# Routing tokens group by group while the attention stage still runs, in a kernel that chains linear attention, a mixture of experts and a gated feed-forward

## The chip, the cores and the metric

The kernel runs on one core of a Trainium2 chip. The metric is the device time of one execution in microseconds (us): the median over several runs. Lower is better.

## The reference, cut to what matters

```python
for t in range(S):                                   # attention: 4 batches, 8 heads, 768 steps, head size 48
    state = alpha[:, :, t, :, None] * state + np.einsum('bhd,bhe->bhde', k[:, :, t], v[:, :, t])
    y[:, :, t] = np.einsum('bhd,bhde->bhe', q[:, :, t], state)
...
logits = x @ w_gate                                  # x: 3072 tokens of 384, 8 experts of 384 x 1024 x 384
e_idx = np.argmax(logits, axis=1)
...
for e in range(E):
    mask = e_idx == e
    h = np.maximum(x[mask] @ w1[e], 0.0)
    out[mask] = gate_w[mask, None] * eom[mask, e, None] * (h @ w2[e])
...
a = x @ w1; b = x @ w2                               # the feed-forward, on all tokens
return ((a * b @ w3) @ w_out)
```

## The kernel before, in words

Everything is float32. Large products are split into a rounded high part and a low part (`HI`, `LO`), and `split_product` multiplies three pairs of them for each block of 128.

**Attention** works on 24 units of 128 tokens. For each unit VectorE (DVE) makes the scaled keys and queries (`prepare`: two scans, `behind` and `before`, and the products `khat` and `qhat`), TensorE (PE) the scores, ScalarE (ACT) copies them to SBUF, GpSimd (POOL) masks them (`affine_select`, two a unit), PE multiplies by the values, and DVE updates the state (`update`). Two units later PE has the gate logits (`gate`), and DVE copies them (`keep_logits`). In units 5 to 22 POOL also subtracts a third of a weight piece (`third_of_piece`). The attention outputs stay in `x_all`.

**Routing** (the first gap) begins when the last unit's logits are there. DVE finds each token's expert, PE counts tokens with two matmuls (`ps_count`), DVE turns counts into row numbers: every expert's rows begin at a tile of 128, so the numbers need the totals of all experts. POOL then scatters the 24 units to the DRAM tensor `sorted_x` by 24 indirect DMAs, and ACT loads the first tile (`load_x`). `sorted_x` was filled with zeros by four large DMAs during attention (`fill_with_zeros`), since the rest of an expert's last tile is read too. While the scatter runs, PE multiplies the feed-forward's w3 by w_out: eight products of 24 matmuls (`w3_product`), seven in this gap and one after the first tile's first product. The last routing tables (`tile_code`, `expert_end`) and the token weights are computed by DVE in the same gap.

**Expert tiles**: 31 tiles, each a transpose (`turn_x`), a first product, a transpose (`turn_h`) and a second product, in a loop. POOL loads the next expert's weights in pieces; expert 1 starts after the scatter.

**The second gap**: the last tile is stored, POOL gathers four units from `sorted_y`, DVE scales them (`scale`), PE transposes them (`turn_group`), and the feed-forward runs in 6 groups (`group`).

Every engine has its own program, in the order in which it is written, and an instruction waits for semaphores at its head; what stands behind it on that engine waits too. DMAs are issued from the SP, ACT and POOL queues.

## Time and profile before

| what | value |
|---|---|
| runs | 847.09 us median of 3 (845.69 to 850.36) |
| the profiled execution's own time | 847.13 us |
| its span, first to last instruction | 845.4 us |
| TensorE clock granted, mean of full speed | 0.979 |
| PE busy | 801.2 us (95%) |
| DVE busy | 341.4 us (40%) |
| POOL busy | 273.6 us (32%) |
| ACT busy | 227.5 us (27%) |

The busy times are of the whole span, and the stages differ much: the attention ends at 167.5 us, the first expert tile starts at 217.1, and the feed-forward's first product at 536.3. Times below are from the span's start.

### The profile page before, as it was taken

How to read it: one execution, taken by the hardware profiler on the slowest of the kernel's cores; microseconds unless marked ns; L12 is line 12 of the kernel's file. 1: busy time of each engine (PE TensorE's matmuls, PEld its weight loads, DVE VectorE, ACT ScalarE, POOL GpSimd, SP SyncE). 2: the span in 40 equal slices, each digit the busy share in tenths (PEclk: the TensorE clock that was granted, in tenths of full speed). 3: DMA queues.
4: the chain of work that ended last, by engine and by line, in shares of the span. 5: the costliest groups of instructions: out<-in, count | busy, mean ns of one | idle time of the engine just before them, and what ended most of it. 6: DMA issues, size and time to landing. Idle time of an engine off the chain costs nothing.

```text
span 845.4 us, 13807 instructions
## 1 busy us (share of the span) xinstructions
PE 801.2 (95%) x4671; PEld 708.4 (84%) x4672; DVE 341.4 (40%) x550; ACT 227.5 (27%) x428; POOL 273.6 (32%) x201
## 2 busy tenths in 40 slices
PE   5999999886799999999999996799999999999998
PEld 4999999886699999999999995688888888888886
DVE  7899999572122222222222220331333313233130
ACT  2443343332122222222222221221222212223130
POOL 3366666247612534762626610210100101000000
PEclk9999999989799999999999998799999999999999
DMA  5777987656833748784947810210000101000000
GB/s 178 245 243 242 314 311 256 215 183 214 246 127 121 261 143 286 254 273 145 293 151 249 254 37 23 71 37 38 26 26 25 37 37 38 25 12 0 37 1 38
DMA packets 46513, 120.74 MB, mean 143 GB/s; under 512 B 4752, under 2 KB 19856, under 8 KB 46480
## 3 DMA queue, kind: packets, MB, share of 16 engines
q1 hardware_dynamic: 18000, 54.62, 20.1%
q0 software_dynamic: 13664, 39.33, 14.1%
q10 hardware_dynamic: 14816, 26.35, 9.2%
q8 instruction: 21, 0.34, 0.2%
q14 instruction: 12, 0.10, 0.0%
HBM read 68.57 MB, written 21.82 MB: 107 GB/s over the span
## 4 chain that ended last, share of the span: by engine, by line
PE 90%; POOL 3%; issue 3%; DVE 2%; DMA 1%; ACT 1%; POOLq 0%; ACTq 0%; DVEq 0%
PE bank L456 67%; PE bank L403 5%; PE bank L386 3%; PE bank L507 3%; PE bank L405 3%; PE bank L423 3%; POOL sorted_x L349 2%; PE bank L415 2%; PE bank L391 2%; PE bank L481 1%; PE bank L432 1%; PE bank L551 1%; DMA xd<-sorted_y,slot 0%; DMA sorted_x<-x_all,slot 0%; POOL xd L370 0%
## 5 line engine op out<-in xcount | busy, mean ns | idle before, releaser
L456 PE MATMUL bank<-xdt,wt 128*128 128x512 f32 x864 | 200.8, 393 | 1.5 <-DVE xdt L965 1.5
L456 PEld LDWEIGHTS bank<-xdt,wt 128*128 128x128 f32 x864 | 163.3, 190 | 36.2 <-issue 1.9
L456 PE MATMUL bank<-wt,ht_r 128*128 x744 | 139.1, 342 | 2.4 <-DVE ht_r L834 2.4
L456 PE MATMUL bank<-wt,xt_r 128*128 x558 | 136.8, 399 | 2.0 <-DVE xt_r L929 1.4
L456 PEld LDWEIGHTS bank<-wt,ht_r 128*128 128x128 f32 x744 | 130.1, 190 | 2.8 <-issue 2.6
L313 POOL TENSOR_TENSOR wt<-stage,wt 128x1536 fp32r<-128x1536 f32 x32 | 112.2, 3506 | 50.9 <-DMA wt<-stage 50.6
L456 PEld LDWEIGHTS bank<-wt,xt_r 128*128 128x128 f32 x558 | 103.5, 190 | 23.4 <-issue 2.6
L456 PE MATMUL bank<-c_r,wp 128*128 128x512 f32 x432 | 101.4, 395 | 0.0
L456 PEld LDWEIGHTS bank<-c_r,wp 128*128 128x128 f32 x432 | 81.4, 188 | 19.0
L834 DVE TENSOR_TENSOR ht_r<-bank,ht_r 128x512 fp32r<-128x512 f32 x62 | 40.0, 687 | 127.4 <-ACT ht_r L647 127.4
L370 POOL DMA_INDIRECT xd<-sorted_y,slot x24 | 24.4, 1015 | 201.1 <-PE bank L551 111.9
L977 DVE TENSOR_TENSOR c_sb<-bank,a_sb 128x512 f32<-128x512 f32 x48 | 33.2, 692 | 132.5 <-PE bank L456 131.9
L329 POOL TENSOR_SCALAR_AFFINE_SELECT att<-att 128x512 f32<-128x512 f32 x48 | 44.2, 944 | 68.8 <-ACT att L603 68.8
L741 ACT CAST c_r<-c_sb 128x512 fp32r<-128x512 f32 x48 | 29.8, 621 | 111.8 <-DVE c_sb L977 111.8
L285 POOL DMA_DIRECT2D wt<-stage x36 | 24.6, 686 | 93.3 <-PE bank L456 80.3
L403 PE MATMUL bank<-v_nat,att 128*128 128x48 f32 x384 | 54.4, 264 | 0.0
L929 DVE TENSOR_TENSOR xt_r<-bank,xt_r 128x384 fp32r<-128x384 f32 x31 | 17.3, 558 | 86.6 <-ACT xt_r L688 86.6
L403 PEld LDWEIGHTS bank<-v_nat,att 128*128 128x128 f32 x384 | 51.0, 193 | 0.0
L980 DVE TENSOR_TENSOR c_r<-c_sb,c_r 128x512 fp32r<-128x512 f32 x48 | 33.2, 693 | 33.3 <-ACT c_r L741 33.3
L698 ACT COPY yn<-bank 128x384 f32<-128x384 f32 x31 | 14.9, 480 | 104.5 <-PE bank L456 104.5
L405 PE MATMUL bank<-carried,qhat 128*128 128x96 f32 x192 | 41.0, 295 | 0.0
L688 ACT CAST xt_r<-bank 128x384 fp32r<-128x384 f32 x31 | 14.9, 480 | 96.0 <-PE bank L481 96.0
(109 smaller groups left out, 881.5 us busy)
## 6 DMA issues: line engine op xcount, KB each, us to landing
wt<-stage POOLq DMA_DIRECT2D x36, 768.0 KB, 6.1
stage<-in_stream SPq DMA_DIRECT2D x32, 768.0 KB, 5.0
qk_t<-in_qk SPq DMA_DIRECT2D x24, 512.0 KB, 5.7
al_t<-in_alpha SPq DMA_DIRECT2D x24, 258.5 KB, 3.3
sorted_x<-zero_row ACTq DMA_DIRECT2D x4, 1536.0 KB, 11.6
xn<-sorted_x ACTq DMA_DIRECT2D x31, 192.0 KB, 2.4
sorted_y<-yn ACTq DMA_DIRECT2D x31, 192.0 KB, 1.9
v_nat<-in_v SPq DMA_DIRECT2D x24, 192.0 KB, 3.0
```

Source lines behind the costliest of these rows:

```text
L313: g.tensor_tensor(dst[LO], src, f32(dst[HI]), ALU.subtract).then_inc(weights, 1)
L329: g.affine_select(out=att[:, i % 2, r, :, :], in_=att[:, i % 2, r, :, :], compare_op=ALU.is_ge, fill=0.0, base=0, pattern=[[0, NP], [1, P] ...
L386: last = t.matmul(ps_s[r][:, p * P:(p + 1) * P], lhsT=khat[half, i % 2, p * P:(p + 1) * P], rhs=qhat[half, i % 3, p * P:(p + 1) * P], star ...
L403: t.matmul(ps_y[:, at_:at_ + D], lhsT=att[:, i % 2, r, p, :], rhs=v_nat[:, i % VD, 2 * p + r, :], start=r == 0, stop=r == 0, skip_group_ch ...
L405: last = t.matmul(ps_y[:, p * 2 * D:(p + 1) * 2 * D], lhsT=qhat[:, i % 3, p * P:(p + 1) * P], rhs=carried[:, i % 3, p, :], start=False, st ...
L423: last = t.matmul(ps_v[:, p * 2 * D:(p + 1) * 2 * D], lhsT=khn[:, p * P:(p + 1) * P], rhs=v_nat[:, i % VD, 2 * p:2 * p + 2, :].rearrange(" ...
L456: last = t.matmul(dst, lhsT=left(l, c), rhs=right(r, c), start=c == 0 and (l, r) == (HI, HI), stop=c == blocks - 1 and l == LO)
L507: last = t.transpose(ps_t[f // 4][:, f % 4 * P:(f % 4 + 1) * P], hn[:, f * P:(f + 1) * P], ident[:])
L741: s.copy(c_r[:, HI, f, :], c_sb[:, f % 2, :]).then_inc(c_high, 1)
L834: d.tensor_tensor(ht_r[:, n, LO, 4 * m:4 * m + 4, :].rearrange("p c t -> p (c t)"), banks[m][:, :], f32(ht_r[:, n, HI, 4 * m:4 * m + 4, :] ...
L977: d.tensor_tensor(c_sb[:, f % 2, :], ps_ab[f % 2 * 2 + 1][:, :], a_sb[:, f % 2, :], ALU.mult).then_inc(c_made, 1)
L980: d.tensor_tensor(c_r[:, LO, f, :], c_sb[:, f % 2, :], f32(c_r[:, HI, f, :]), ALU.subtract).then_inc(c_low, 1)
```

## The change

- Units are routed in nine groups: three of four units, then six of two. When a group's logits are complete, DVE finds its experts (`choose`) and adds up running counts (`upto`); PE ranks the group with two small matmuls (`rank_group`); DVE makes its row numbers (`assign`); POOL scatters its units, at most two in each later unit of the attention (`scatter`). ACT takes over the copy of logits, one for each group (`take_logits`).
- Every expert has a region of 3200 rows of its own in `sorted_x`, so that a row number needs only the counts so far. Tiles are found in it by a table `row_code`, from which ACT loads a register for each tile.
- The four zero fills are gone. SP writes 128 rows of zeros behind each expert's last token, at rows that it loads from `free_row`: expert 0's before the first tile is loaded, seven others after. SP, no longer ACT, loads the first tile. SP's loads of expert weights (`load_stage`) now stand behind these.
- Of the eight w3 products three stand in the first gap, one after the first tile's first product, one between the last tile's transpose and its second product, two and a half in the second gap, and the last half after `turn_group(0)`.
- The tables, the row numbers for the gather and the token weights are computed after the first tile was asked for.

```diff
+    GROUPS = [(0, 4), (4, 8), (8, 12), (12, 14), (14, 16), (16, 18), (18, 20), (20, 22), (22, 24)]
...
@@ SP
+            sp.wait_ge(free_made, 1)
+            clear_end_of(0, first_pad)
+            sp.wait_ge(first_pad, 16)
+            sp.wait_ge(scattered, 16 * U)
+            sp.dma_start(xn[:, :], sorted_x[E * REG:E * REG + P, :]).then_inc(x_in, 16)
+            for e in range(1, E):
+                clear_end_of(e, other_pads)
             for n in range(FIRST, PIECES):
                 load_stage(n)
@@ POOL
+            g.memset(upto[:, 0, :], 0.0).then_inc(zeroed, 1)
...
+            scatter_step = []
+            for u in range(U):
+                ready = GROUPS[group_of[u]][1] + 3
+                while scatter_step.count(ready) == 2 and ready < U:
+                    ready += 1
+                scatter_step.append(min(ready, U))
...
-            pool.wait_ge(pad_out, 16 * (CH - 2))
-            for i in range(U):
-                g.indirect_dma_start(
...
             pool.wait_ge(scattered, 16 * U)
-            pool.wait_ge(tables, 1)
+            pool.wait_ge(routed, 1)
             split_expert(1)
@@ PE
+            def rank_group(n):
+                a, b = GROUPS[n]
+                pe.wait_ge(counted, n + 1)
+                wait(pe, slots_made, n)
+                dst = ps_rank[:, 0:(b - a) * E]
+                t.matmul(dst, lhsT=later[:], rhs=hot[:, a:b, :].rearrange("p u e -> p (u e)"), start=True, stop=False)
+                t.matmul(dst, lhsT=ones[:], rhs=upto[:, a:b, :].rearrange("p u e -> p (u e)"), start=False,
+                         stop=True).then_inc(ranked, 1)
...
             pe.wait_ge(weights, WO)
-            for i in range(FC - 1):
-                w3_product(i, i % 2)
+            w3_part(0, front)
+            rank_group(len(GROUPS) - 1)
+            pe.wait_ge(updated, U)
+            t.matmul(ps_total, lhsT=ones[:], rhs=upto[:, U, :], start=True, stop=True).then_inc(ranked, 1)
+            w3_part(0, rear).then_inc(wp_made, 1)
+            pe.wait_ge(slots_made, len(GROUPS))
+            pe.wait_ge(free_made, 1)
+            w3_product(1)
...
+            w3_part(2, front)
             pe.sem_inc(tile_done, 1)
             turn_x(0)
-            first_product(0, experts_of(0)[0])
-            w3_product(FC - 1, (FC - 1) % 2)
+            w3_part(2, rear).then_inc(wp_made, 1)
+            first_product(0, 0)
+            w3_product(3)
             turn_x(1)
             turn_h(0)
+            pe.wait_ge(tables, 1)
...
             turn_h(NT - 1)
+            w3_product(4)
             second_product(NT - 1, this)
+            w3_product(5)
+            w3_product(6)
+            w3_part(7, front)
...
             turn_group(0)
-            pe.wait_ge(wp_high, FC)
-            pe.wait_ge(wp_low, FC)
+            w3_part(7, rear).then_inc(wp_made, 1)
             pe.wait_ge(weights, PIECES)
             group(0, True)
@@ ACT
             x_parts(0)
+            act.wait_ge(tables, 1)
+            act.wait_ge(other_pads, 16 * (E - 1))
             load_x(1)
+            wp_high_part(2)
...
@@ DVE
+            def choose(n):
+                dve.wait_ge(logits_in, n + 1)
+                turn(d.tensor_reduce(top[:, a:b], lg, AX_X, ALU.max))
+                turn(d.tensor_tensor(key[:, a:b, :], lg, each(top), ALU.is_ge))
+                turn(d.tensor_tensor(key[:, a:b, :], key[:, a:b, :], rev_w, ALU.mult))
+                turn(d.tensor_reduce(ktop[:, a:b], key[:, a:b, :], AX_X, ALU.max))
+                turn(d.tensor_tensor(hot[:, a:b, :], rev_w, each(ktop), ALU.is_equal))
+                for u in range(a, b):
+                    total_of = d.tensor_tensor(upto[:, u + 1, :], upto[:, u, :], hot[:, u, :], ALU.add)
+                    if u < b - 1:
+                        turn(total_of)
+                total_of.then_inc(counted, 1)
+                dve.wait_ge(counted, n + 1)
...
             for i in range(U):
                 if i + 1 < U:
                     prepare(i + 1)
-                if i > 1:
-                    keep_logits(i - 2)
                 update(i)
+                for n, (a, b) in enumerate(GROUPS):
+                    if i == b + 2:
+                        assign(n)
+                    if i == b + 1:
+                        choose(n)
```

On DVE, at the end of unit 5 of the attention (the first group's choice), the order before is this (`state` is the end of `update(5)`, `behind` the start of `prepare(7)`):

```order
L798 TENSOR_TENSOR carried<-state,decay 128x384
L811 COPY logit<-bank 128x16
L806 TENSOR_TENSOR state<-bank,carried 128x384
L773 SCALAR_TENSOR_TENSOR behind<-al_t,fresh 128x516
L778 RECIPROCAL seed<-behind 128x4
```

and now this, with the first group's `assign` at the end of the unit that follows:

```order
L875 TENSOR_TENSOR carried<-state,decay 128x384
L883 TENSOR_TENSOR state<-bank,carried 128x384
L904 TENSOR_REDUCE top<-logit 128x4
L905 TENSOR_TENSOR key<-logit,top 128x32
L906 TENSOR_TENSOR key<-key,rev 128x32
L907 TENSOR_REDUCE ktop<-key 128x4
L908 TENSOR_TENSOR hot<-rev,ktop 128x32
L910 TENSOR_TENSOR upto<-upto,hot 128x8 x4
L850 SCALAR_TENSOR_TENSOR behind<-al_t,fresh 128x516
...
L921 TENSOR_TENSOR key<-bank,hot 128x32
L923 TENSOR_REDUCE rank<-key 128x4
L924 SCALAR_TENSOR_TENSOR slot<-ktop,rank 128x4
```

The logit copy has left DVE; nine small operations now stand between one unit's `update` and the next unit's `prepare`, and three more one unit later.

On PE, from the last gate product to the first tile's first product (`bank<-wo,ht_r` is the w3 product, 24 matmuls each; `ident,xn` is `turn_x`; `wt,xt_r` the tile's first product), before:

```order
L415 MATMUL bank<-gates,x_t 128x16 x3
L470 MATMUL bank<-hot,later 128x192
L471 MATMUL bank<-hot,ones 128x192
L456 MATMUL bank<-wo,ht_r 128x384 x168
L481 MATMUL bank<-ident,xn 128x128 x3
L486 TENSOR_LOAD tile_code
```

and now:

```order
L447 MATMUL bank<-gates,x_t 128x16 x3
L502 MATMUL bank<-wo,ht_r 128x384 x12
L473 MATMUL bank<-hot,later 128x16
L474 MATMUL bank<-upto,ones 128x16
L524 MATMUL bank<-upto,ones 128x8
L502 MATMUL bank<-wo,ht_r 128x384 x48
L535 MATMUL bank<-ident,xn 128x128 x3
L502 MATMUL bank<-wo,ht_r 128x384 x12
L502 MATMUL bank<-wt,xt_r 128x512 x18
```

168 matmuls of w3 stood ahead of the first tile, and 72 do now. On POOL, around the first scatter (`att` is the mask of a unit, `wo<-stage,wo` a third of a weight piece), the order now is:

```order
L356 AFFINE_SELECT att<-att 128x512 x2
L318 TENSOR_TENSOR wo<-stage,wo 128x512
L347 DMA sorted_x<-x_all,slot 28800x384 x2
L356 AFFINE_SELECT att<-att 128x512 x2
L318 TENSOR_TENSOR wo<-stage,wo 128x512
```

Two scatters stand behind a unit's mask and third, and ahead of the next unit's mask. Before, all 24 stood behind the last mask.

## Rows read from the trace of the kernel before

**Rows 1.** Stages: length, busy us by engine, granted PE clock, DMA share, GB/s

```profile
22.40:53.60 31.20, 31.09 (x305) 29.60 (x306) 29.15 (x44) 12.69 (x26) 15.91 (x14) 1.00 0.75 242
53.60:156.00 102.40, 100.70 (x976) 95.40 (x976) 101.30 (x145) 40.31 (x81) 64.77 (x52) 1.00 0.77 261
```

**Rows 2.** The chain that ended last, first gap: start us, us, what

```profile
166.66 0.86 PE bank L415 x6
...
209.82 2.59 DMA sorted_x<-x_all,slot
212.43 2.35 DMA xn<-sorted_x
...
217.13 9.94 PE bank L456 x42
```

**Rows 3.** One unit of the attention in time order: start us, us, engine, line, tile

```profile
105.11 0.16 DVE L811 COPY logit<-bank 128x16 f32<-128x16 f32 x1
105.19 0.54 DVE L806 TENSOR_TENSOR state<-bank,carried 128x384 f32<-128x384 f32 x1
...
106.68 1.75 POOL L329 TENSOR_SCALAR_AFFINE_SELECT att<-att 128x512 f32<-128x512 f32 x2 [2.51 <-ACT att L603]
...
107.85 1.66 DVE L789 TENSOR_TENSOR_SCAN before<-al_t,seed 128x516 f32<-128x516 f32 x1
...
108.40 2.18 POOL L300 TENSOR_TENSOR wt<-stage,wt 128x512 fp32r<-128x512 f32 x1
...
109.54 1.58 DVE L794 TENSOR_TENSOR qhat<-qk_t,before 128x512 f32<-128x512 f32 x1
...
111.22 1.16 PE L386 MATMUL bank<-qhat,khat 64*128 64x128 f32 x16
```

**Rows 4.** Start of the kernel, time order

```profile
3.81 0.41 POOL L263 MEMSET zero_row<- 128x384 f32 x1
3.95 1.23 DVE L773 TENSOR_TENSOR_SCAN behind<-al_t,fresh 128x516 f32<-128x516 f32 x1 [1.90 <-POOL ones L262]
...
7.23 0.69 DVE L794 TENSOR_TENSOR qhat<-qk_t,before 128x512 f32<-128x512 f32 x1
```

**Rows 5.** First gap in time order: routing on DVE, POOL's first scatter, w3 parts

```profile
167.75 0.35 DVE L858 TENSOR_REDUCE top<-logit 128x24 f32<-128x192 f32 x1
...
174.28 0.17 DVE L887 TENSOR_SCALAR need<-need 128x8 f32<-128x8 f32 x1
174.48 0.17 DVE L888 TENSOR_TENSOR_SCAN end<-ones,need 128x8 f32<-128x8 f32 x1
...
177.11 0.18 DVE L896 CAST slot<-ktop 128x24 uint32<-128x24 f32 x1
...
178.23 1.19 POOL L349 DMA_INDIRECT sorted_x<-x_all,slot  x1 [19.12 <-DVE slot L896]
...
189.06 1.29 DVE L842 TENSOR_TENSOR ht_r<-w3n,ht_r 128x512 fp32r<-128x512 f32 x2 [3.10 <-ACT ht_r L654]
189.23 1.38 POOL L349 DMA_INDIRECT sorted_x<-x_all,slot  x1 [0.30 <-issue]
```

**Rows 6.** PE's clock in one microsecond of the first gap; columns as in the first group

```profile
168.00:169.00 1.00, 0.00 (x0) 0.00 (x0) 0.90 (x4) 0.47 (x2) 0.00 (x0) 0.94 1.05 398
```

**Rows 7.** A w3 product, the loop's first product, time order

```profile
222.72 4.35 PE L456 MATMUL bank<-wo,ht_r 128*128 128x384 f32 x24
...
228.89 4.39 PE L456 MATMUL bank<-wt,xt_r 128*128 x18 [0.62 <-issue]
```

**Rows 8.** Second gap and start of the feed-forward, time order

```profile
516.87 6.02 PE L456 MATMUL bank<-wt,ht_r 128*128 x24 [2.39 <-DVE ht_r L834]
...
533.32 0.56 DVE L958 TENSOR_TENSOR xd<-xd,weight 128x384 f32<-128x384 f32 x1 [0.83 <-DMA xd<-sorted_y,slot]
...
536.33 18.74 PE L456 MATMUL bank<-xdt,wt 128*128 128x512 f32 x72 [1.49 <-DVE xdt L965]
...
556.14 16.60 PE L456 MATMUL bank<-xdt,wt 128*128 128x512 f32 x72
```

More of the change, by code:

```diff
@@ L101, in build @@
         wp = at("wp", [P, 2, FC, DM], F32R, wp_at)
-        (qk_t, al_t, behind, before, fresh, seed, khat, qhat, khn, att, state, carried, whole_inv, decay, v_nat,
-         x_t) = region(
+        (qk_t, al_t, behind, before, fresh, seed, khat, qhat, khn, att, state, carried, decay, v_nat,
+         x_t, later) = region(
             nc.sbuf_usable_end,
@@ L115, in build @@
+        (logit, top, shifted, key, rev, ktop, hot, cmp_, upto, rank, place, need, end, start, total, esum, zsel,
+         jgrid, kgrid, tilef, codef, rowf) = [
             nc.alloc_sbuf_tensor_at(n, s, F32, offset=o) for n, s, o in _packed(base[0] - 4 * 4 * WCOLS + 4 * U * DM, [
                 ("logit", [P, U, 2 * E]), ("top", [P, U]), ("shifted", [P, U, E]), ("key", [P, U, E]),
-                ("rev", [P, E]), ("ktop", [P, U]), ("hot", [P, U, E]), ("cmp_", [P, NT, E]), ("tot", [P, U, E]),
@@ L447, in _, with split_product @@
             turn_tokens(U - 1)
+            rank_group(len(GROUPS) - 2)
             gate(U - 1)
-            def split_product(dst, left, right, blocks, before_block=None):
-                for c in range(blocks):
+            def split_product(dst, left, right, blocks, before_block=None, part=None):
+                for c in range(blocks) if part is None else part:
                     if before_block is not None:
@@ L674, in wp_high_part @@
                 s.copy(wp[:, HI, i, :], ps_wp[i % 2][:, 0:DM]).then_inc(wp_high, 1)
-            for i in range(1, FC):
-                w3_high_part(i)
-                next_w3(i - 1)
-                if i == FC - 1:
-                    act.wait_ge(scattered, 16 * U)
-                    load_x(0)
-                wp_high_part(i - 1)
+            w3_high_part(0)
+            keep(U - 1)
+            turned(U - 1)
+            take_logits(len(GROUPS) - 1)
+            act.wait_ge(updated, U)
+            w3_high_part(1)
+            next_w3(0)
+            wp_high_part(0)
+            w3_high_part(2)
+            next_w3(1)
+            wp_high_part(1)
+            w3_high_part(3)
+            next_w3(2)
             def x_parts(j):
@@ new lines, in _ @@
+            turn(d.tensor_reduce(need[:], by_expert, AX_X, ALU.add))
+            turn(d.tensor_scalar(need[:], need[:], 1.0, None, ALU.max))
+            turn(d.tensor_tensor_scan(end[:], ones[:, 0:E], need[:], 0.0, ALU.mult, ALU.add))
+            d.tensor_tensor(start[:], end[:], need[:], ALU.subtract).then_inc(route, 1)
+            d.tensor_scalar(expert_end[:], end[:], 1.0, None, ALU.add).then_inc(route, 1)
+            d.tensor_tensor(jgrid[:], jgrid[:], end[:, E - 1:E].to_broadcast([P, NT]), ALU.min).then_inc(route, 1)
@@ new lines, in _ @@
+            turns[0] += 3
+            dve.wait_ge(route, turns[0])
+            turn(d.tensor_tensor(cmp_[:], jgrid[:].unsqueeze(2).to_broadcast([P, NT, E]), over_tiles(end[:]),
+                                 ALU.is_gt))
+            turn(d.tensor_reduce(tilef[:], cmp_[:], AX_X, ALU.add))
+            turn(d.tensor_tensor(cmp_[:], cmp_[:], over_tiles(need[:]), ALU.mult))
+            turn(d.tensor_reduce(rowf[:], cmp_[:], AX_X, ALU.add))
+            turn(d.tensor_tensor(rowf[:], jgrid[:], rowf[:], ALU.subtract))
```

306 lines of the change are left out of this document (170 added, 136 removed).

## The prediction

> **What bounds the kernel now.** I read the busy times by stage first. In the main part of the attention a unit takes 6.40 us (102.40 over 16), DVE is busy in 101.30 of those 102.40 us and PE in 100.70; in the five units before, where POOL has hardly any weight thirds, a unit takes 6.24 and PE has no gap [rows 1]. So DVE sets the pace with PE just behind it. One unit in order of time confirms it: `qhat` ends at 111.12 and the scores that need it start at 111.22 [rows 3]. The same rows show why DVE is full: it takes turns with POOL. `before`, 1.23 us as the like scan `behind` is at the start [rows 4], takes 1.66 behind the masks; then POOL's third, started at 108.40, lasts until 110.58; and `qhat`, 0.69 when nothing is in its way [rows 4], takes 1.58 and ends 0.54 behind the third [rows 3]. Some 1.3 us of a unit are such waits.
>
> Then the chain that ended last. The last gate product ends at 167.52, the first tile's product starts at 217.13: 49.6 us, led by routing, the 24 scatters (178.23 to 209.82, one each 1.37 us), their landing 2.59 after the last one starts, and the load of the first tile, 2.35 [rows 2, 5]. PE has some 30 us of w3 work in it (seven products of 4.35 [rows 7]) and waits for the rest. The expert tiles are PE's alone and are not touched. The second gap has a wait of 2.39 us ahead of the last second product, and the feed-forward starts at 536.33, behind the last `scale` that ends at 533.88; its first 72 matmuls take 18.74 us, a later set 16.60 [rows 8].
>
> **The change, part by part.** The base is the profiled execution's 847.13 us (span 845.4, 1.7 around it), equal to the median, 847.09.
>
> *Start.* DVE now waits for four of POOL's memsets and not for two. `zero_row` ends at 4.22 and the new small one stands behind it; DVE started at 3.95 [rows 4]. With some 0.1 for the new one: **+0.4**.
>
> *Attention.* DVE's additions come between `update` and `prepare`, where DVE is the bound, so they count in full. A dependent operation on 8 columns starts 0.20 after the one before it (174.28 to 174.48), that is its 0.17 and 0.03; on 192 columns it is 0.35 and 0.03 [rows 5]. By a line between them 32 columns cost 0.22 and 16 cost 0.21. A choice of four units is five such and four of 8 columns, 1.9 us; of two units 1.45. An `assign` is two and an unawaited one, 0.6. The last choice within the loop and the last `assign` there stand behind the last `prepare` and delay nobody. On the path are three choices of 1.9, four of 1.45 and six assigns of 0.6: 15.1 us. The logit copies leave DVE, at 0.08 each (105.11 to 105.19 [rows 3]), in 18 units where DVE leads: -1.4. Turn-taking changes: POOL's first mask comes at a fixed time after the scores, and where an `assign` or a choice has pushed `behind` onto it, masks and third block DVE a little more. I put 0.15 for each of 13 units, +1.8. Sum **+15.5**. Bounds: if the masks run in the choices' reductions, some 0.6 in each of 7 choices is saved, +11; if all that POOL does in a unit (two masks and a third, some 2.2 us) blocks DVE where 1.3 does now, 13 times 0.9 more, +25.
>
> PE's `rank_group` is two matmuls of 16 columns; three gate products of that width take 0.86 [rows 2], so 0.6 in a unit, which ends inside DVE's longer one (6.24 and 0.6 against 6.4 and 0.6 in the `assign` units where it stands). ACT has a copy for each group, as long as a logit copy, off the path. POOL gets two scatters, 2.7 us, in ten units. They follow the third (which ends 110.58) and the next mask would come at 106.68 and 6.40, 113.08 [rows 3]: 2.5 us of room, enough but for 0.2 plus an occasional weight DMA, and a mask is needed only in the next unit's `attend`. That they wait for row numbers costs nothing, since `assign` ends ahead of the mask that stands before them. The zero fills took no time of any engine on the path; nothing is counted for them.
>
> *First gap.* Two chains run from the last gate product. PE's own: three w3 products, 13.05; the last group's ranking and the totals, three small matmuls, 0.86; the transposes of the first tile, three, at most another 0.86; 0.2 for the second w3 block's low part, which DVE makes behind the last `assign`. Sum 15.0. The other: logit copy 0.2, choice 1.45, ranking 0.6, `assign` 0.6, then POOL, which started 0.94 after the row numbers were ready [rows 5], one more scatter ahead of the last 1.37, its landing 2.59, the load 2.35: the tile is there after 10.1 us. PE asks for it after two and a half products and the ranking, 11.9. So PE leads and stays warm. 15.0 in place of 49.6: **-34.6**. The bound on the bad side is a tile that comes late: 1.8 us of slack, then one for one.
>
> The first product and the w3 product behind it took 9.94 in a cold start [rows 2]; warm they are 4.39 and 4.35 [rows 7]: **-1.2**.
>
> What is queued behind the new waits: ACT's `load_x(1)` waits for SP's seven zero writes, and the exponentials, the token weights and w3's later parts stand behind it. A write is a register load and a DMA. Neither has a row on SP; PE's gap ahead of the loop's first product, a register load in it, is 0.62 [rows 7], and an issue below a load's 2.35. From SP's start on the first tile's load, 7.8 us after the gate, at 1 us each it is 14.8, landing 2.35, `load_x(1)` 2.35: 19.5, against PE's need after 15.0 and 8.74, 23.7. Nothing is lost. At 2.35 each it would be 29, a stall of 5. I take nothing, and keep 5 for the range. SP's weight loads come later too, but expert 1's weights are needed only four tiles on. ACT's register load in each tile falls into its wait for the second product.
>
> *Second gap.* PE goes on from 514.48 (516.87 less the wait) with a w3 product, 4.35, and the second product, warm 4.35: 523.2, where it ended at 522.89. The store, the gather and `scale` follow 0.3 later, 534.2. PE has two and a half products, 10.9, until 534.1, then the last three transposes and half a product, 2.2: the feed-forward starts at some 537.0, 0.7 later. Its first 72 matmuls are warm, 2.1 less. **-1.4**. Its wait for the last w3 part comes one step in, 4 us after the part is made.
>
> Sum: 0.4 + 15.5 - 34.6 - 1.2 - 1.4 = **-21.3**, so **825.8 us**. Four w3 products, 17.4 us, are in it twice, out of the first gap and into the second's waiting.
>
> **The rivals.**
>
> *The attention pays more* (2 in 10). For: DVE has no room, and PE now waits 1.5 to 2 us in each unit with a choice. PE's granted clock had fallen by the end of 168 to 169, less than 1.5 us after its last product at 167.52 [rows 6], and a product begun cold took 6.02 where 4.35 is usual [rows 7, 8]. Against: PE worked with gaps there already, and its work in the unit is not the bound by as much as the choice adds. Seven such falls at 1.7 are +12, 838; the port's bound alone gives +9.5, 835.
>
> *It pays less* (1 in 10): +11 for the attention, 821.
>
> *The new waits bite* (1 in 10): SP's zero writes late, or the first tile, 3 to 5 us: 829 to 831.
>
> *A scatter holds DVE up* (0.5 in 10), the other side. 18 scatters lie in units that DVE bounds. If each kept DVE from its operations for its 1.37, the attention would lose another 24.7, and the kernel would stand at 850.5, slower; it is a loss from 1.2 us each on. Against it: two operations of DVE with both inputs in SBUF took 1.29, 0.65 each, from 189.06 on, with a scatter beginning at 189.23 [rows 5]. The Trainium skill, SBUF — State Buffer, section Who interferes with whom, says that a DVE instruction with two SBUF inputs and a GpSimd instruction that reads SBUF exclude each other, the later one waiting in full; that fits the third and `qhat`, and a scatter reads its row numbers from SBUF, so by that rule the loss would be there. The row on the scatter does not bear it out.
>
> That the change fails to move the scatters is not a case: the last group's four alone can end on the path, and they are counted.
>
> **How the numbers follow.** The sum as it stands has 5.5 in 10, and on its own lies in 820 to 831. The range takes in the port's bound and most of the clock's case: 818 to 838 leaves out the last rival and the ends of the first, some 2 in 10. 0.5% is 4.2 us, about what a measurement of this kernel can tell from no change: the first three rivals are all beyond it, faster. Faster 0.92, the same 0.04 (the last rival in part, or two others together), slower 0.04.
>
> **What would show it.** The last gate product at some 183.5 in place of 167.5; units with a choice of 7.8 to 8.3 us, with an `assign` of 7.0, plain ones of 6.3 to 6.4; 15 us from the gate to the first tile's product, with no PE wait over 0.5 and the clock at full; `load_x(1)` landing before PE's `turn_x(1)`; the feed-forward 14 us after the last second product, its first 72 matmuls at 16.6. It is wrong if plain units with scatters grow (the last rival), if PE's matmuls in units with a choice are at half clock, or if PE waits for the first or second tile.

## The result

The changed kernel takes 837.25 us (median of four runs) where the kernel before takes 847.98: a ratio of 0.9862, interval 0.9834 to 0.9889, 10.7 us or 1.3% faster. One execution, 849.82, showed a lower granted clock and is left out of the ratio; the other three lie from 834.66 to 838.38. The forecast was 825.8, so half of the forecast gain came. The profiled execution took 836.11, its span 834.3.

The stages of that execution beside those of before. The first windows of the changed kernel answer to [rows 1]: the units from the third to the sixth, which hold no routing, and then the 17 with it (columns: window, length, busy time of PE, PE's weight loads, DVE, ACT and POOL, granted PE clock, DMA share, GB/s); behind them two pairs of units, each a unit with a choice at its start and the one that follows.

```profile
18.90:43.79 24.89, 24.89 (x246) 23.74 (x245) 23.22 (x33) 10.09 (x20) 11.57 (x10) 1.00 0.77 261
43.79:180.19 136.40, 123.67 (x1067) 117.67 (x1066) 124.56 (x210) 44.25 (x93) 83.71 (x74) 0.89 0.60 195
...
73.14:81.61 8.47, 6.74 (x65) 6.40 (x66) 8.09 (x18) 3.04 (x7) 2.59 (x4) 1.00 0.77 219
81.61:92.01 10.40, 10.39 (x62) 9.95 (x62) 7.69 (x14) 2.04 (x4) 6.72 (x5) 0.58 0.62 206
...
136.88:145.53 8.65, 6.74 (x65) 6.40 (x66) 8.34 (x16) 2.52 (x5) 4.72 (x6) 0.95 0.70 235
145.53:157.28 11.75, 11.74 (x62) 11.20 (x62) 7.92 (x13) 2.11 (x4) 6.36 (x5) 0.50 0.43 121
```

Before, a unit took 6.40 at a clock of 1.00. Now the mean is 8.02, and PE is granted 0.89. In a choice's unit PE has 6.74 us of work in 8.5 or more: it waits. In the unit behind, PE has the same 62 matmuls to do and is busy all the time, for 10.4 or 11.75 us, because it runs at half clock or little more (0.50 and 0.58 granted); 0.50 is the lower of its two levels, 1.2 GHz.

The first gap, PE in order of time (start, length, engine, line, operation, tile; in brackets an idle time and what ended it), answers to [rows 2, 7]:

```profile
190.82 0.84 PE L447 MATMUL bank<-gates,x_t 128*128 128x16 f32 x6 [0.21 <-ACT x_t L675]
191.51 3.43 PE L502 MATMUL bank<-wo,ht_r 128*128 128x384 f32 x12
...
195.88 10.15 PE L502 MATMUL bank<-wo,ht_r 128*128 128x384 f32 x48
205.87 0.49 PE L535 MATMUL bank<-ident,xn 128*128 128x128 f32 x3
206.11 2.35 PE L502 MATMUL bank<-wo,ht_r 128*128 128x384 f32 x12
208.30 4.28 PE L502 MATMUL bank<-wt,xt_r 128*128 128x512 f32 x18
212.42 4.35 PE L502 MATMUL bank<-wo,ht_r 128*128 128x384 f32 x24
218.40 0.55 PE L535 MATMUL bank<-ident,xn 128*128 128x128 f32 x3 [1.63 <-DMA xn<-sorted_x]
...
220.83 1.41 PE L502 MATMUL bank<-wt,xt_r 128*128 x5 [1.01 <-DVE xt_r L1011]
```

The first tile is there when PE asks for it at 205.87, and from the last gate product (ends at 191.66) to the first product (208.30) it takes 16.64 in place of 49.6. But the second tile is late: PE waits 1.63 for its load and 1.01 for what follows.

By stages, forecast and measured change (us): start and first two units +0.4 and -3.4; the other units +15.5 and +27.6; first gap -34.6 and -33.0; from the first tile's product to the loop's first -1.2 and +0.8; from there to the second group of the feed-forward -1.4 and -2.0; the rest 0 and -1.1. The sum is -11.1, 845.4 to 834.3. The -3.4 says little: the first two units took 14.23 before, 10.43 in this execution, and 12.3 to 13.2 in ten of the eleven kernels below that are made from the changed one; PE comes out of its cold start at different times (the second unit's scores took 1.16 in this execution and 2.08 in the warm kernel's). From first to last scores the attention grew by 23.8; without those two units by 27.6 (from 156.03 - 22.30 = 133.73 to 180.19 - 18.90 = 161.29).

### The profile page after: what moved, and what is told of

Its sections match the earlier page's. It is cut to its first block, busy times and chain, and to the rows that moved or that the text cites. A ratio compares the mean times of both kernels' runs of the same rounds, so it can differ in the third digit from the quotient of the medians.

```text
span 834.3 us, 14117 instructions
## 1 busy us (share of the span) xinstructions
PE 805.2 (97%) x4705; PEld 718.3 (86%) x4706; DVE 360.5 (43%) x612; ACT 228.2 (27%) x438; POOL 268.7 (32%) x202
## 4 chain that ended last, share of the span: by engine, by line
PE 91%; issue 3%; DVE 2%; DMA 2%; SPq 1%; POOL 1%; ACT 0%; ACTq 0%; POOLq 0%; DVEq 0%
PE bank L502 67%; PE bank L436 5%; PE bank L419 4%; PE bank L561 3%; PE bank L438 3%; PE bank L455 3%; PE bank L447 2%; PE bank L424 2%; PE bank L535 1%; PE bank L464 1%; PE bank L609 1%; DMA xn<-sorted_x 1%; DVE behind L850 0%; DMA sorted_x<-zero_row 0%; SPq L229 0%
## 5 line engine op out<-in xcount | busy, mean ns | idle before, releaser
L502 PE MATMUL bank<-xdt,wt 128*128 128x512 f32 x864 | 198.3, 390 | 0.0
L502 PE MATMUL bank<-wt,ht_r 128*128 x744 | 136.9, 338 | 0.0
L502 PE MATMUL bank<-wt,xt_r 128*128 (+1 forms) x558 | 135.2, 396 | 1.2 <-DVE xt_r L1011 1.0
L502 PEld LDWEIGHTS bank<-wt,ht_r 128*128 128x128 f32 x744 | 128.0, 188 | 0.1
L436 PE MATMUL bank<-v_nat,att 128*128 128x48 f32 x384 | 57.9, 276 | 0.0
L436 PEld LDWEIGHTS bank<-v_nat,att 128*128 128x128 f32 x384 | 54.8, 206 | 0.0
L419 PE MATMUL bank<-qhat,khat 64*128 64x128 f32 x384 | 32.5, 316 | 21.2 <-issue 12.5
L419 PEld LDWEIGHTS bank<-qhat,khat 64*128 64x128 f32 x384 | 27.9, 217 | 25.4 <-issue 25.3
L438 PE MATMUL bank<-carried,qhat 128*128 128x96 f32 x192 | 43.3, 309 | 0.0
```

The source lines that it names most:

```text
L419: last = t.matmul(ps_s[r][:, p * P:(p + 1) * P], lhsT=khat[half, i % 2, p * P:(p + 1) * P], rhs=qhat[half, i % 3, p * P:(p + 1) * P], star ...
L436: t.matmul(ps_y[:, at_:at_ + D], lhsT=att[:, i % 2, r, p, :], rhs=v_nat[:, i % VD, 2 * p + r, :], start=r == 0, stop=r == 0, skip_group_ch ...
L438: last = t.matmul(ps_y[:, p * 2 * D:(p + 1) * 2 * D], lhsT=qhat[:, i % 3, p * P:(p + 1) * P], rhs=carried[:, i % 3, p, :], start=False, st ...
L502: last = t.matmul(dst, lhsT=left(l, c), rhs=right(r, c), start=c == 0 and (l, r) == (HI, HI), stop=c == blocks - 1 and l == LO)
```

## The experiments

Twelve kernels, in three groups of four. Their stages, from one profiled execution each (us):

| kernel | median | first two units | third to last scores | last gate to first product | from there to loop's first |
|---|---|---|---|---|---|
| before | 847.98 | 14.23 | 133.73 | 49.63 | 11.76 |
| changed | 837.25 | 10.43 | 161.29 | 16.64 | 12.53 |
| warm | 833.74 | 12.26 | 156.40 | 15.88 | 13.55 |
| one_input | 841.89 | 12.79 | 163.20 | 18.92 | 11.02 |
| late_scatter | 849.44 | 13.19 | 152.83 | 30.63 | 13.31 |
| late_route | 837.26 | 12.45 | 133.81 | 42.10 | 14.23 |
| room | 825.45 | 12.59 | 145.49 | 17.81 | 12.30 |
| spread | 828.23 | 13.02 | 146.33 | 17.53 | 13.60 |
| pads_early | 838.88 | 12.61 | 158.93 | 20.21 | 10.17 |
| all3 | 818.72 | 10.43 | 141.33 | 17.55 | 10.17 |
| split_pads | 838.49 | 12.36 | 162.37 | 17.92 | 10.60 |
| choices_only | 839.37 | 12.30 | 146.88 | 31.38 | 12.85 |
| best1 | 823.33 | 12.67 | 142.06 | 16.39 | 13.33 |
| layout_before | 846.87 | 14.18 | 133.75 | 49.21 | 11.93 |

A profiled execution need not be a typical one: late_scatter's took 846.22, late_route's 844.17, split_pads' 847.11 (with PE at half clock from 184 to 208) and all3's 814.81.

**warm.** PE's waits behind choices are filled.

```diff
+            after_choice = [b + 3 for a, b in GROUPS if b + 3 < U]
             for i in range(U):
+                if i in after_choice:
+                    for n in range(10):
+                        t.matmul(bank[7][:, 0:P], lhsT=ident[:], rhs=ident[:], start=True, stop=True)
                 scores(i)
```

> The changed kernel, with ten more matmuls (128 columns, result not used) on TensorE ahead of the scores for which it waits behind a choice (six units). Theory A, the clock: the 8 us by which attention lost more than forecast are TensorE's clock, which falls in the wait of 1.7 to 2.0 us behind a choice (0.78, 0.58, 0.78 and 0.50 granted in the units that follow). With the waits filled it stays at 1.00, those units take 7.0 to 7.3 in place of 7.81, 10.40, 7.77 and 11.75, and attention (first to last scores) 162 to 164 in place of 171.7; the kernel gains 8 to 10 us. Theory B, the port: VectorE's own operations are held up by GpSimd (the totals took 13.2 us in 20 adds where 0.17 each is 3.4), and TensorE only waits for that. Then the clock is full and the units are as VectorE's work has them, 7.5 to 7.9, the choice units stay at 8.5 to 8.9, and the gain is from the two longest units alone, some 5 us or less.

Measured: 833.74 us, ratio to before 0.9828 (0.9807 to 0.9849); mean granted clock 0.998 (changed: 0.977), and 1.00 in every unit. Two pairs as above, from its windows:

```profile
75.44:84.34 8.90, 8.90 (x86) 8.66 (x86) 8.52 (x19) 2.52 (x5) 2.60 (x4) 1.00 0.67 205
84.34:90.86 6.52, 6.29 (x63) 5.96 (x62) 6.37 (x11) 2.24 (x5) 4.49 (x4) 1.00 0.69 247
90.86:98.06 7.20, 6.29 (x61) 5.96 (x62) 7.13 (x9) 2.80 (x6) 6.90 (x6) 1.00 0.69 211
```

The six units behind a choice take 40.2 us together in place of 52.4: the clock's fall cost 12.3 there, so theory A names a real cost. But attention gained 4.9 (161.29 to 156.40), not 8 to 10. The filling, which stands in seven places, took 2.2 a time where PE had waited 2.1 at most, and so made PE the bound of the choices' units (8.90 of 8.90), and the four plain units between the first choices went from a mean of 6.55 to 7.21. Something else had been hidden under the slow PE.

**one_input.** Totals by a reduction.

```diff
-                    total_of = d.tensor_tensor(upto[:, u + 1, :], upto[:, u, :], hot[:, u, :], ALU.add)
+                    total_of = d.tensor_reduce(upto[:, u + 1, :],
+                                               hot[:, 0:u + 1, :].rearrange("p u e -> p e u"), AX_X, ALU.add)
```

> The changed kernel, with each running total made by one reduction over the choices so far (one input in SBUF) in place of an add of two inputs in SBUF. Theory B, the port: the second total of a choice waited for GpSimd's masks and third (2.58, 2.59, 1.2 us in place of 0.17) because it has two inputs in SBUF. With one input none is held: totals of 0.2 to 0.35, choice units of 7.6 to 8.0 in place of 8.45 to 8.85, PE's wait ahead of the scores under 1.3 and with it fewer or no clock falls; attention 160 to 166 in place of 171.7. Rival C: the hold only moves on to the scan that follows, which has two inputs in SBUF as well, and attention stays within 3 us of 171.7. Theory A alone (the nine operations themselves, 1.5 to 1.9 us, are what lets the clock fall) says the falls stay, 0.50 to 0.78 in the units behind choices.

What was behind it, in the changed kernel, in order of time at a choice's end:

```profile
137.94 0.98 POOL L347 DMA_INDIRECT sorted_x<-x_all,slot  x1 [0.31 <-issue]
...
138.44 0.17 DVE L908 TENSOR_TENSOR hot<-rev,ktop 128x16 f32<-128x16 f32 x1
138.65 2.78 DVE L910 TENSOR_TENSOR upto<-upto,hot 128x8 f32<-128x8 f32 x2
138.93 1.24 POOL L356 TENSOR_SCALAR_AFFINE_SELECT att<-att 128x512 f32<-128x512 f32 x2
140.13 1.26 POOL L318 TENSOR_TENSOR wt<-stage,wt 128x512 fp32r<-128x512 f32 x1
141.46 1.23 DVE L850 TENSOR_TENSOR_SCAN behind<-al_t,fresh 128x516 f32<-128x516 f32 x1
...
145.53 2.08 PE L419 MATMUL bank<-qhat,khat 64*128 64x128 f32 x16 [1.92 <-issue]
```

Two additions of 8 columns, 0.17 each elsewhere, end with POOL's third at 141.4: the masks came first and kept the second one out until all three of POOL's operations were done. It was not so at every choice. At the first one, four additions took 0.17, 0.61, 0.55 and 1.20, one operation of POOL for each of the last three:

```profile
45.50 2.63 DVE L910 TENSOR_TENSOR upto<-upto,hot 128x8 f32<-128x8 f32 x4
```

The place of the first rows with the reduction:

```profile
157.58 0.85 DVE L910 TENSOR_REDUCE upto<-hot 128x8 f32<-128x136 f32 x2
158.46 3.55 DVE L850 TENSOR_TENSOR_SCAN behind<-al_t,fresh 128x516 f32<-128x516 f32 x1
```

and POOL there:

```profile
158.44 1.24 POOL L356 TENSOR_SCALAR_AFFINE_SELECT att<-att 128x512 f32<-128x512 f32 x2
159.63 1.27 POOL L318 TENSOR_TENSOR wt<-stage,wt 128x512 fp32r<-128x512 f32 x1
```

Here the reductions were over when the masks began. At an earlier choice they ran beside the masks and took 0.28 to 0.33 each all the same:

```profile
107.10 1.22 POOL L356 TENSOR_SCALAR_AFFINE_SELECT att<-att 128x512 f32<-128x512 f32 x2 [2.51 <-ACT att L663]
107.11 1.33 DVE L910 TENSOR_REDUCE upto<-hot 128x8 f32<-128x72 f32 x4
```

So the reductions are not held, but the scan behind them is: 3.55 at 158.46 in place of 1.23. Rival C was right: the hold moves on, attention 163.20, two units at 0.50, and the kernel is slower (841.89; 0.9932, 0.9907 to 0.9956).

**late_scatter**: `scatter_step.append(U)` for all units.

> The changed kernel, with all 24 scatters behind the loop (choices and slots stay early). Rival D, the scatters: if the scatters within attention hold VectorE or TensorE up, attention falls from 171.7 by up to 18 x 1.0 us; theories A and B say it stays within 2 us. The first gap becomes 24 scatters of 1.3 us, 31 to 33 us behind the last choice's slots or earlier from 190 on, landing 2.6, load 2.4: some 33 to 36 us in place of 16.6, so the kernel is 15 to 20 us slower than the changed one, 852 to 857.

Attention fell by 8.5 (161.29 to 152.83), not by less than 2: theory D has a cost that I had put at nothing. Of the 8.5, 5.8 lie in the six units behind a choice (52.4 and 46.6 together), where PE's clock fell less, 1.9 in the choices' units and 0.8 in the plain ones; how much is the scatters' own and how much the clock's in these two executions is not shown. The kernel took 849.44 (1.0021, 0.9995 to 1.0046). What a scatter does is seen in two plain units at full clock, POOL and `qhat` in the warm kernel (two scatters behind the third of the unit before):

```profile
61.45 1.07 POOL L347 DMA_INDIRECT sorted_x<-x_all,slot  x1 [1.09 <-issue]
62.82 1.00 POOL L347 DMA_INDIRECT sorted_x<-x_all,slot  x1 [0.30 <-issue]
63.83 2.52 POOL L356 TENSOR_SCALAR_AFFINE_SELECT att<-att 128x512 f32<-128x512 f32 x2
...
65.96 2.17 DVE L875 TENSOR_TENSOR qhat<-qk_t,before 128x512 f32<-128x512 f32 x1
```

and with late scatters:

```profile
63.79 1.75 POOL L356 TENSOR_SCALAR_AFFINE_SELECT att<-att 128x512 f32<-128x512 f32 x2 [2.51 <-ACT att L663]
...
66.65 1.57 DVE L871 TENSOR_TENSOR qhat<-qk_t,before 128x512 f32<-128x512 f32 x1
```

The scores of these units began at 61.01 and 61.93. The masks start 2.82 behind them in place of 1.86, at the moment the second scatter is over; they then meet other operations of DVE, and the unit takes 7.23 in place of 6.40.

**late_route.** All routing behind the loop.

```diff
                 update(i)
-                for n, (a, b) in enumerate(GROUPS):
-                    if i == b + 2:
-                        assign(n)
-                    if i == b + 1:
-                        choose(n)
...
             w3_low_part(0)
-            assign(len(GROUPS) - 2)
-            choose(len(GROUPS) - 1)
+            choose(0)
+            for n in range(1, len(GROUPS)):
+                choose(n)
+                assign(n - 1)
             assign(len(GROUPS) - 1)
```

(PE's `rank_group` and all scatters stand there too.)

> The changed kernel, with all choices, rankings, slots and scatters behind the loop: what is left of the change is one region per expert, zeros at the regions' ends alone and the w3 blocks shared between the two gaps. Attention goes back to 148.0 less the logit copies' 1.4, 146.6. The first gap is led by the scatters: 2.5 to the first of them, 24 of 1.37, landing 2.59, load 2.35, and 1.5 to the first product, 42 in place of 16.6. Sum against the changed kernel: -25.1 and +25.4, that is no difference (835 to 839): routing within attention, as it stands, would be worth nothing, and the gain of 10.7 comes from the other parts. If the early routing is worth what the forecast said (15.5 paid, 25 or more won), this kernel stands 8 to 10 us above the changed one.

837.26 us, ratio 0.986 (0.9829 to 0.989): the same as the changed kernel's. Attention is 133.81, the kernel before's 133.73, and the first gap 42.10. Routing within the attention, as built, pays 27.5 us and wins 25.5 and some behind it, which is nothing; the 10.7 us come from what is left, groups with regions of their own, zeros and the sharing of w3, which I did not take apart. One part of it stands in the rows, though:

```profile
168.76 1.07 POOL L347 DMA_INDIRECT sorted_x<-x_all,slot  x1 [10.96 <-DVE slot L921]
```

The first scatter starts 2.6 behind the last gate product (166.20), where before it started 10.7 behind (178.23 and 167.52 [rows 2, 5]). By the code, the first groups' row numbers need neither the last unit's logits nor the totals of all experts. That is about the 7.5 us by which this kernel's first gap is shorter than the 49.63 before.

**room.** Fewer thirds and scatters in a unit.

```diff
-                while scatter_step.count(ready) == 2 and ready < U:
+                while ready < U and scatter_step.count(ready) == (1 if ready < third_step[4] else 2):
...
-                for n in range(FIRST):
+                for n in range(4):
                     if 0 <= i - third_step[n] < 3:
...
+            pool.wait_ge(tables, 1)
+            for n in range(4, FIRST):
+                for t in range(3):
+                    third_of_piece(n, t)
             pool.wait_ge(scattered, 16 * U)
```

> The changed kernel, with room on GpSimd: the low parts of weight blocks 4 and 5 (six thirds, one in each of the last units before) are made behind the loop, when the tile tables are written, and while thirds run a unit has at most one scatter. Theory D, the scatters push the masks back: two scatters behind a third end 1 us past the masks' time, the masks then hold up VectorE's next two operations and the third its qhat (2.17 in place of 1.57); units with two scatters took 7.20 where the same ones without took 6.40. Then plain units go back to 6.4, the last six have no third to wait for, and attention falls from 171.7 to 161 to 166; the kernel gains 6 to 10. If clock falls alone are the excess, attention changes only as falls come or go, 169 to 172. Rival: the six thirds hold VectorE up between the tables and the second tile, and 2 to 5 us are given back there.

825.45 (0.9741, 0.9704 to 0.9777), 11.8 below the changed kernel, more than the 6 to 10 expected; attention 145.49. Two late units without a third, one behind a unit with a choice and one with a choice in it:

```profile
140.78:147.00 6.22, 6.22 (x62) 5.93 (x61) 6.07 (x13) 2.52 (x5) 4.86 (x5) 1.00 0.93 317
147.00:153.67 6.67, 6.67 (x66) 6.38 (x65) 6.36 (x15) 2.61 (x6) 3.54 (x3) 1.00 0.66 217
```

PE has no gap in either, and the scatters beside the masks, three in the first window and one in the second, cost nothing. In the last five units before the last scores (6.67, 6.22, 6.67, 6.22 and 6.67), where no third stands, choices and scatters are hidden behind PE.

**spread.** The totals of a group one unit later than its choice (`totals(n)` at `i == b + 2`), `assign` at `i == b + 4`, `rank_group` at `i == b + 3`.

> The changed kernel, with a choice spread over two units: the five operations of the choice in one, the running totals and the assign of the group before in the next. VectorE does the same operations. Theory A, the clock: no wait of TensorE ahead of scores is over 1.1 us, no clock falls, attention 164 to 167 in place of 171.7. Theory B, the port: the totals meet the masks no longer (they end 0.5 us before them), and the same 164 to 167 follow with totals of 0.2; but if what follows on VectorE is held in their place, attention stays at 169 to 172 with totals at 0.2 and the scan or khat behind them longer by as much.

828.23 (0.9774, 0.9722 to 0.9827), attention 146.33. The choices' units and those behind them take 7.1 to 7.5, PE's longest wait ahead of scores is 1.20, and the clock is full up to the last scores. Two of these units:

```profile
109.58:116.71 7.13, 6.75 (x66) 6.42 (x66) 6.92 (x13) 2.40 (x6) 6.70 (x6) 1.00 0.68 205
116.71:124.06 7.35, 6.29 (x62) 5.96 (x62) 7.11 (x14) 2.73 (x6) 4.84 (x3) 1.00 0.78 249
```

The same operations on the same engines cost 12.6 us in place of 27.6; one group's totals and one `assign`, 1.0 us by the forecast's price, have moved behind the last scores. There the clock did fall: from the last scores to the last gate product this execution took 13.51 at 0.87, the changed kernel's 11.47. The gain is more than theory A promised, and with the clock full it also takes the totals out of the masks' way, so the two theories are not told apart by it.

**choices_only**: spread, with `scatter_step.append(U)`.

> The changed kernel with a choice spread over two units, and all 24 scatters behind the loop: within attention there are only the choices, totals, rankings and assigns, and no wait long enough for the clock to have fallen in the spread kernel. Attention without any of them took 146.3. By the forecast's price of the operations (15.1 us) it takes 161; if part of them fills time in which VectorE waited for GpSimd's masks and thirds, 156 to 159. Against the spread kernel's 159.4 it says what two scatters a unit cost there: by the rows of the kernel with late scatters 0.8 in some six units, 4 to 6 us. The kernel itself is led by late scatters, 840 to 848.

Attention 146.88 (the kernel 839.37; 0.9896, 0.9859 to 0.9933). The price of choices and assigns by themselves, spread, is 13.1 us, and the scatters within the spread kernel's attention cost next to nothing (146.33 with them; this execution without them has one fall, a unit of 8.06 at 0.81 where others took 7.1). My expectation that they cost 4 to 6 there was wrong: in units of 7.2 us POOL has the time.

**pads_early.** Zero writes all at once, first tile by ACT.

```diff
@@ SP
             clear_end_of(0, first_pad)
-            sp.wait_ge(first_pad, 16)
-            sp.wait_ge(scattered, 16 * U)
-            sp.dma_start(xn[:, :], sorted_x[E * REG:E * REG + P, :]).then_inc(x_in, 16)
             for e in range(1, E):
@@ ACT
             next_w3(1)
+            act.wait_ge(first_pad, 16)
+            act.wait_ge(scattered, 16 * U)
+            act.dma_start(xn[:, :], sorted_x[E * REG:E * REG + P, :]).then_inc(x_in, 16)
             wp_high_part(1)
```

> The changed kernel, with all eight zero writes issued by SyncE as soon as the totals are known, and the first tile loaded by ScalarE. My theory of the first gap: the seven writes (7.04 us, one each 1.0) behind the first tile's load let the second tile's load start at 213.3 and TensorE wait 1.63 for it and 1.01 for what follows; early, they land by 209, the second load starts behind the tables and TensorE waits for none of it: 2 to 2.6 us off the stretch from the first product to the loop's first product (12.5), the kernel 1.5 to 2.5 faster than the changed one. Rival: the second tile is late for another reason (the tables, ScalarE's order), and the stretch stays at 12 or more.

838.88 (0.988, 0.9853 to 0.9906), no gain. The second stretch is 10.17, as expected, with no wait for the second tile; but the first tile came later and the first gap took 20.21. The chain there:

```profile
198.41 5.03 DMA sorted_x<-x_all,slot
...
203.52 4.27 DMA xn<-sorted_x
```

**split_pads.** SP writes for experts 1 to 4 behind the first tile's load, POOL for 5 to 7 once all scatters have landed.

> The changed kernel, with the seven later zero writes shared: SyncE issues four behind the first tile's load as before, GpSimd three once all scatters have landed. With all eight ahead of the scatters' landing, the last scatter landed 5.03 after its start in place of 2.55 and the first tile's load took 4.27, so the stretch to the first product grew from 16.64 to 20.21 and gave back the 2.4 won behind it. Theory: the zero writes' packets stand ahead of the scatter's and the load's. Behind the landing they delay neither: 16.6 to 17 to the first product, 10.2 to 11 from there to the loop's first, the kernel 1.5 to 2.5 us faster than the changed one. Rival: the load of the second tile takes its 5 us for another reason (the weights' loads behind it), and the second stretch stays over 12.

838.49 (0.9852, 0.9815 to 0.9889). The second stretch is short again, 10.60, and PE has no wait for the second tile. But a good part of that is only a later first product: behind the last gate product the second tile's transposes begin at 26.7 in the changed kernel, 28.5 in pads_early and 26.4 here, and one_input, with the writes as they were, has 11.02 behind a first gap of 18.92. That the second load waits for the zero writes is seen in the changed kernel itself: the last one lands at 212.35, the load is issued at 213.32. And the last scatter, started at 210.96, lands 4.5 later with one zero write ahead of it, not seven: my theory of the landing falls. What agrees in all profiles of the changed kernel and its variants is ACT's load of a w3 block (512 KB). Where it was issued 0.34 to 0.38 us ahead of the last scatter (warm, one_input, spread, pads_early, all3, split_pads, best1), the scatter's landing was known 4.5 to 5.1 after its start; where it was issued 1.4 or more behind or several us ahead (the changed kernel, room, late_scatter, late_route, choices_only), 2.6. No run changed that alone, so it stays an inference.

**all3 and best1.** Room and spread together, with early zero writes (all3) or shared ones (best1).

> The three edits together: room on GpSimd, a choice spread over two units, early zero writes. If the causes are the three named, the gains add: attention 158 to 162, the stretch behind the first product 10 to 11, the kernel 818 to 824. If one cause stands for all (clock falls set off by the longest wait), it is no better than the best of the three by more than the zero writes' 2 us.

> Room on GpSimd, a choice spread over two units, and the zero writes shared between SyncE and GpSimd behind the scatters' landing. If the causes add: attention 151.8 to 154, 16.6 to 17.6 to the first product, 10.2 to 11 behind it, the kernel 815 to 819. If the early zero writes of the kernel with all three edits cost nothing there, no better than its 818.7.

all3: 818.72 (0.9646, 0.9623 to 0.9668), attention 141.33; 29 us below the kernel before and the best of all. The gains in attention overlap, 15.8 by room and 15.0 by spread alone and 20.0 together. best1: 823.33 (0.9698, 0.967 to 0.9726), attention and first gap as good (142.06, 16.39), but 13.33 behind the first product. POOL's later zero writes pushed its six thirds to 190.55, onto DVE's low parts of a w3 block, which took 1.28 elsewhere:

```profile
190.55 3.80 POOL L318 TENSOR_TENSOR wt<-stage,wt 128x512 fp32r<-128x512 f32 x3
194.51 4.58 POOL L318 TENSOR_TENSOR wt<-stage,wt 128x512 fp32r<-128x512 f32 x3 [0.17 <-POOL wt L318]
```

and from the chain of the same kernel:

```profile
190.71 5.89 DVE ht_r L969 x2
```

That is the rival that was written down for room. In all3 the thirds began 4.3 ahead of the first product (185.41 and 189.70), here 1.1 ahead (191.63).

**layout_before.** The kernel before, with the changed kernel's order of feed-forward tiles in SBUF.

> The kernel before, with only the changed kernel's places in SBUF for the feed-forward's tiles (scaled rows, their transposes, the two products). In the changed kernel and in all variants of it the stretch from the second group's transposes to the end is 288.6 to 289.4, before 290.5, a group's 216 matmuls 49.17 in place of 49.49. If the places make the difference, it is 289.4 here; if not, 290.5. The rest of the kernel is unchanged, 846 to 848.

846.87 (0.9992, 0.9973 to 1.001), the rest behind the second group 290.5 as before. The places are not what shortened the rest by 1.1 us; that stays open.

## Why the prediction was half right

**First gap: right.** -33.0 for -34.6. PE led, the tile was early, as the two chains said. That PE stays warm was wrong, though: two stretches of w3 products ran at 0.63 and 0.59 (windows of the changed kernel):

```profile
191.60:194.74 3.14, 3.14 (x14) 3.13 (x14) 1.20 (x7) 1.22 (x3) 1.96 (x2) 0.63 0.60 204
195.88:200.00 4.12, 4.12 (x16) 4.12 (x17) 1.78 (x7) 0.20 (x1) 2.02 (x2) 0.59 0.27 100
```

That is some 2.9 us lost (0.37 x 3.14 and 0.41 x 4.12), and more than the 1.6 that are missing; the rest of the 15.0 was counted a little high.

**Attention: the step that failed.** The prediction put +15.5 (+11 to +25) and it was +27.6, beyond its upper bound. The terms that were too small are the turn-taking with POOL and the scatters; PE's clock was no term of the sum, but a rival. Term by term, each from the difference of two kernels in one execution each:

- "15.1 us" for the operations: 13.1 by choices_only, what turn-taking is left there included, with one group's totals and one `assign` (1.0) outside the stretch. The price of dependent small operations, read from the rows of the late routing [rows 5], was about right.
- "Logit copies leave DVE, -1.4": nothing (133.81 for 133.73 in late_route). A plain unit is a ring: scores, ACT's copy, two masks, the third, and `qhat` 0.54 behind the third's end [rows 3], then scores again. DVE's work ahead of the masks has slack in it; I had read DVE's full row as the bound, where part of its busy time is waiting for POOL.
- "Turn-taking +1.8" (13 units at 0.15 are 1.95): 6.0 in its place, 1.0 of it the totals and `assign` just named, late_scatter (152.83) less choices_only (146.88): a choice in one piece pushes totals or scan onto masks and third, the scores 1.7 to 2.0 us late, and PE's clock down. The rival that named the clock had 2 in 10 and a price of +12 for seven falls; warm measured 12.3 in the units behind the choices. It came true in part, as what PE loses there POOL and DVE win back.
- Scatters "enough room": 8.5 (161.29 less 152.83), with what PE's clock did in these two executions. I counted 2.5 us of room for 2.7 of scatters and called the 0.2 nothing; in the rows the masks came 0.96 late and the unit took 0.8 more. Two more executions of the same attention (pads_early, split_pads) gave 158.93 and 162.37, so this term is 6 to 9.5 against that one execution of late_scatter, and so much varies from one run to another as falls come or go.

13.1, 6.0 and 8.5 make 27.6 by the way they are formed. That the operations, turn-taking and scatters together cost it is shown by late_route (none of it) and all3 (7.6 left); how it is split between the clock and POOL's turns is not.

**A scatter holds DVE up (0.5 in 10): not so.** The loss that the rows show is from masks behind the scatters, and it vanishes where POOL has time (146.33 with, 146.88 without). The Trainium skill, SBUF — State Buffer, section Who interferes with whom, says that a DVE instruction with two SBUF inputs and a GpSimd instruction that reads SBUF exclude each other. The masks and thirds bear that out (a total of 0.17 took over 2.5, a reduction was not held). The scatters do not: `hot` at 138.44 has two inputs in SBUF and took its 0.17 beside a scatter that ran from 137.94 to 138.92. The same section of the Trainium skill gives a reason, which it calls inferred: making a DMA's descriptors needs the write side of the shared port, and such an instruction of DVE takes its read side alone. The prediction had read the rule as if it took in a scatter.

**First tile, -1.2: +0.8.** The third rival in part. SP's writes went at 1.0 each, as estimated (the row below), but its load before them began 9.4 after the gate and not 7.8, they land some 3.5 later where 2.35 was counted, and the second load took 5.03 (213.32 to 218.35) where 2.35 was counted: 26.7 after the gate and not 19.5, against a need at 23.7.

```profile
202.14 7.04 SPq L230 DMA_DIRECT2D sorted_x<-zero_row  x7
```

With the writes issued earlier or shared, PE had no wait for the second tile (pads_early, split_pads), yet its transposes began at 28.5 and 26.4 behind the gate, in all3 and best1 at 25.9 and 26.2, in place of 26.7: under 1 us sooner at best.

**Second gap, -1.4: -2.0.** Right. The feed-forward starts 14.0 behind the end of the last second product (528.49 and 514.53), 14 was forecast, and its first 72 matmuls take 16.53, for 16.6 forecast and 18.74 before [rows 8].

So of the sum's five terms the attention's was off by 12 and the first tile's by 2; the short first units hid 3.8 of that in this execution. That was luck: ten of the eleven kernels made from it took 1.8 to 2.8 more there, and 837.25 lies close to the upper end of the forecast's range, 838. Of the signs that were named ahead, five of the choices' units were 8.4 to 8.9 and two 7.3 (7.8 to 8.3 named), and plain ones 6.2 to 6.9 (6.3 to 6.4). Two signs that were named as what would make the forecast wrong did show: PE's matmuls at half clock, in units behind a choice, and PE's wait for the second tile.

## What to carry to other kernels

Where an engine is paced by turns with another, price an added operation by what it pushes into the other's turn, and not by its length: some 13 to 15 us of routing cost 27.6 in one piece and 7.6 when it was split over units and six of POOL's thirds were moved out of its way. A wait of 2 us on PE in a full pipeline cost up to 5 more in the unit behind it, so what makes PE wait is better spread. And check what a change is worth without its costly part: the kernel with all routing left behind the loop was as fast as the change itself.

## What the runs showed of the hardware

- PE's clock fell in units behind a wait, but not behind each: in room a wait of 1.75 ahead of scores was followed by a unit at 1.00, and one of 1.09 by a unit at 0.78; spread had waits up to 1.20 with no fall up to the last scores, and a fall behind a wait of 1.05 there. Once down, a unit of 62 matmuls took up to 11.75 us in place of 6.3. What decides it the runs do not show.
- A DVE operation with two inputs in SBUF can wait for POOL's whole run, two masks and a third: a scan of 1.23 took 3.55, an addition of 0.17 took 2.58. It can also get its turn between them: four additions at 45.50 took 0.17, 0.61, 0.55 and 1.20. What decides it the runs do not show.
- A scatter's landing was 2.6 us, or 4.5 to 5.1 behind a load of 512 KB issued 0.37 us before it (inferred, above).
- The first two units took 10.4 to 14.2 us in executions of nearly the same code.
